# One broadcast DMA in place of two for the route list of a routed expert layer

## The diff under test

SyncE loads the list with one DMA whose source has a leading axis of stride 0 and size 2, where it issued two DMAs of 64 partitions each from the same source. VectorE waits for 16 on `list_in`, not 32.

```diff
@@ -481,8 +481,8 @@
             sp.wait_ge(x1_out, 16 * (G - 1))
             sp.wait_ge(x1_tr, NT)
             sp.wait_ge(entries_out, 16 * NT)
-            for j in range(SIDES):
-                sp.dma_start(lst[j * QT:(j + 1) * QT, :, :].rearrange("p c e -> p (c e)"), route_list.rearrange("(p c) e -> p (c e)", p=QT)).then_inc(list_in, 16)
+            sp.dma_start(lst[:, :, :].rearrange("p c e -> p (c e)"),
+                         route_list.rearrange("(o p c) e -> o p (c e)", o=1, p=QT).broadcast_to((SIDES, QT, 2 * COLS))).then_inc(list_in, 16)
 
             sp.wait_ge(gathered[1], 16)
             for e in range(2, E2):
@@ -1198,7 +1198,7 @@
 
             dve.wait_ge(table_ok, 1)
             first_columns = [column_at(i) for i in range(1, 4)]
-            dve.wait_ge(list_in, 16 * SIDES)
+            dve.wait_ge(list_in, 16)
             for i in range(1, 4):
                 make_ids(i, first_columns[i - 1])
             second, at_second = set_at(1), waits_at(1)
```

## The computation

```python
# 1. block-sparse attention: q, k, v of (2, 8, 768, 64) -> x of (1536, 512)
# 2. a dense mixture of 4 experts on every row
for e in range(4):
    h = np.maximum(x @ w1[e], 0.0)                  # 512 -> 1024
    out += p[:, e:e + 1] * (h @ w2[e])              # 1024 -> 512
# 3. a routed layer of 8 experts: only rows with a positive skip score are computed
do_compute = x @ w_skip > 0
xc = x[do_compute]
logits = xc @ w_gate
e_idx = np.argmax(logits, axis=1)
gate_w = probs[np.arange(len(xc)), e_idx]           # softmax of the logits, at e_idx
for e in range(8):
    mask = e_idx == e
    h = np.maximum(xc[mask] @ v1[e], 0.0)
    y[mask] = gate_w[mask, None] * (h @ v2[e])
out = x.copy(); out[do_compute] = xc + y
```

## Where the time went without the edit

| what | value |
|---|---|
| median of 3 runs | 762.61 us (761.28 to 763.57) |
| profiled execution, its own time | 763.57 us |
| its span in the profile | 761.8 us |
| TensorE matmul busy | 732.8 us, 96% of the span |
| VectorE / ScalarE / GpSimd busy | 288.5 / 204.6 / 67.6 us |
| chain that ended last | PE 93%, DVE 3%, DMA 2% |

### Profiler output for the unedited kernel

How to read it: one execution, slowest core, us unless ns; L and a number is a source line. 1 busy time by engine, 2 the same in 40 slices (tenths; PEclk the granted TensorE clock), 3 DMA queues, 4 the chain that set the end, 5 groups by cost and what they waited for, 6 DMA issues and landing times.

```text
span 761.8 us, 12544 instructions
## 1 busy us (share of the span) xinstructions
PE 732.8 (96%) x4608; PEld 608.0 (80%) x4609; DVE 288.5 (38%) x816; ACT 204.6 (27%) x498; POOL 67.6 (9%) x97
## 2 busy tenths in 40 slices
PE   4699999999999999999999999999999997999997
PEld 4488898988998989989898998989898983344444
DVE  4978674452442212144221214422323235541341
ACT  3745454451331201133120113302020201431330
POOL 2521000000000000000000000000101012322321
PEclk9979999999999999999999999999999999999999
DMA  9885722213311000031100003232020194999100
GB/s 205 197 195 106 144 64 59 49 28 111 108 59 55 1 1 0 0 111 55 55 0 0 0 0 110 80 142 83 8 76 18 66 380 156 344 393 394 71 6 20
DMA packets 76947, 75.22 MB, mean 99 GB/s; under 512 B 54088, under 2 KB 54364, under 8 KB 76512
## 3 DMA queue, kind: packets, MB, share of 16 engines
q1 hardware_dynamic: 74240, 69.92, 29.7%
q0 software_dynamic: 2656, 4.66, 1.9%
HBM read 66.82 MB, written 8.24 MB: 99 GB/s over the span
## 4 chain that ended last, share of the span: by engine, by line
PE 93%; DVE 3%; DMA 2%; issue 1%; ACT 1%; POOL 1%; SPq 0%; DVEq 0%; POOLq 0%
PE ps L1251 24%; PE ps L1253 23%; PE ps L1252 23%; PE ps L1539 7%; PE ps L1516 7%; PE ps L1313 2%; PE ps L1285 1%; PE ps L1436 1%; PE ps L1299 1%; PE ps L1523 1%; PE ps L1264 1%; DMA acc<-stage 1%; PE ps L1426 1%; PE ps L1498 1%; PE ps L1274 1%
## 5 line engine op out<-in xcount | busy, mean ns | idle before, releaser
L1251 PE MATMUL ps<-xt_hi,w_hi 128*128 128x384 f32 (+1 forms) x508 | 172.9, 340 | 0.0
L1253 PE MATMUL ps<-xt_hi,w_lo 128*128 128x384 f32 (+1 forms) x508 | 170.2, 335 | 0.0
L1252 PE MATMUL ps<-xt_lo,w_hi 128*128 128x384 f32 (+1 forms) x508 | 170.0, 335 | 0.0
L720 ACT ACTIVATE h_hi<-ps 128x384 fp32r<-128x384 f32 x128 | 62.9, 492 | 358.4 <-PE ps L1253 358.2
L1251 PE MATMUL ps<-w_hi,h_hi 128*128 128x512 f32 x384 | 151.8, 395 | 0.0
L1253 PE MATMUL ps<-w_hi,h_lo 128*128 128x512 f32 x384 | 149.9, 390 | 0.0
L1252 PE MATMUL ps<-w_lo,h_hi 128*128 128x512 f32 x384 | 149.7, 390 | 0.0
L938 DVE SCALAR_TENSOR_TENSOR h_lo<-ps,h_hi 128x384 fp32r<-128x384 f32 x128 | 71.2, 556 | 166.3 <-ACT h_hi L720 166.1
L1251 PEld LDWEIGHTS ps<-xt_hi,w_hi 128*128 128x128 f32 x508 | 95.4, 188 | 1.7 <-issue 0.8
L1252 PEld LDWEIGHTS ps<-xt_lo,w_hi 128*128 128x128 f32 x508 | 95.5, 188 | 0.5
L1253 PEld LDWEIGHTS ps<-xt_hi,w_lo 128*128 128x128 f32 x508 | 95.4, 188 | 0.0
(11 more groups left out here) (172 smaller groups left out, 599.6 us busy)
## 6 DMA issues: line engine op xcount, KB each, us to landing
sets<-in_moe_w SPq DMA_DIRECT2D x64, 512.0 KB, 5.1
stage<-in_moe_w SPq DMA_DIRECT2D x24, 512.0 KB, 3.8
stage<-in_k SPq DMA_DIRECT2D x16, 192.0 KB, 4.0
acc<-in_v SPq DMA_DIRECT2D x4, 768.0 KB, 6.2
x_rows<-acc SPq DMA_DIRECT2D x4, 768.0 KB, 4.0
out_rows<-acc SPq DMA_DIRECT2D x4, 768.0 KB, 5.4
acc<-in_moe_w POOLq DMA_DIRECT2D x4, 512.0 KB, 4.7
acc<-in_moe_w SPq DMA_DIRECT2D x4, 512.0 KB, 4.5
```

What stands on the lines that cost most here:

```text
L720: nc.scalar.activation(h_hi[:, f, :], ps[:, f % 2, 0:GT], ACT.Relu).then_inc(h_hi_ok, 1)
L1251: mm(dst, a_hi, b_hi, start=start, stop=False)
L1252: mm(dst, a_hi, b_lo, start=False, stop=False)
L1253: return mm(dst, a_lo, b_hi, start=False, stop=stop)
```

## A guess before measuring

TensorE was taken to bound the kernel where the change acts. The sum was 762.61 us minus 0.0 to 0.07 us for the gathered rows; the forecast was 762.5 us, no change, with a range of 761.0 to 764.0 us.

## Measured

Slower: a run takes 0.60% more time than it did.

| | before | after |
|---|---|---|
| median | 762.97 us (761.28 to 763.57, 4 runs) | 767.45 us (766.85 to 768.04, 4 runs) |
| ratio, 95% interval | | 1.0060 (1.0046 to 1.0075) |
| profiled execution, span | 763.57 us, 761.8 us | 767.31 us, 765.5 us |

The account below looks back on a forecast made before the run.

Parts of the forecast that it names:

- The change saves half of 1.17 us of issuing: SyncE's queue: one of two list DMA issues goes, so the wait for the list can lose about 0.6 us.
- The ids come at 644.1 instead of 644.72: VectorE's wait for the list ends near 644.1 us; GpSimd's gather of tile 1 moves from 645.74 to about 645.1.
- strongest way to the other side: List load: stride-0 axis of two uses fewer DMA engines, list about 4 us later; slower by over 0.3% had chance 0.10.
- The load is not on the chain: Chain runs through first tile's layer 2, tile 1's transposes, a VectorE copy and layer 1 at 649.37, without the list load.
- The gathered rows cost TensorE 0.07 us at most: First tile's layer 2 took 3.67 us against 3.60 later without an awaited gather, so at most 0.07 us to win.
- the slower case: Late list delays gather, second tile's weight copy and layer 1 by nearly 4 us: 766.3 us; over 0.3% slower, chance 0.10.

## Afterwards

### Why the prediction was wrong

**What happened.** The kernel went from 762.97 to 767.45 us, because the combined list load ran on 2 of the 16 DMA engines and not on 16. Its source has a leading axis of size 2 in place of 64 plain rows. It took 6.50 us from issue to landing, where the two plain loads were both there 3.04 us after the first issue (641.52 to 644.56). The DMA share while it ran was 0.12, that is 2 of 16, and 2 engines reported a landing where each load of before had 16. The row ids, the gather of tile 1 and TensorE's transposes all hang on that landing.

**Shown to be the number of engines.** With the source plain again but each load cut to 62 rows (2 x 31, so that again only 2 engines can share them; 2 reported for each load) the list was again 6.4 us in coming and the kernel took 766.36 us, against 761.79 for the kernel before beside it and 767.26 for the changed one. By themselves, behind the kernel's work, a load with an axis of 2 took 6.67 us with stride 0 and 6.54 us with a real stride, one with a stride-0 axis of 16 took 2.88 us, and one of 128 plain rows 2.45 us. Neither the doubled reads nor the single DMA is to blame.

**"The change saves half of 1.17 us of issuing."** Right by itself: the one issue took 0.60 us. It was taken for the whole effect on the load.

**"The ids come at 644.1 instead of 644.72."** This is the step that failed: from the shorter issue it reckoned that the row ids, and the gather behind them, would come 0.6 us sooner, and so put the load's own time to landing down as unchanged. For 128 plain rows in one DMA that would have held (2.45 us); for this source it did not. Measured from the first issue, the ids came at 6.66 us instead of 3.20. The time to landing went with the number of engines that shared the rows, and the source pattern in the diff, (2, 64, 384), showed that it would be cut differently. The prediction named this as its strongest way to the other side, and gave a slower time by over 0.3% a chance of 0.10; no row of the profile before could tell the two apart, so the 2 in the new pattern deserved more weight than that.

**"The load is not on the chain."** True, and of no use against a delay. What counts is the slack, the time by which the rows could have come later without holding up TensorE, and the trace of before has it:

```profile
644.68 3.25 PEld L1539 LDWEIGHTS ps<-sets,acc 128*64 128x64 f32 x32 [0.94 <-issue]
...
648.32 0.20 PEld L1498 LDWEIGHTS ps<-ident,acc 128*128 128x128 f32 x2 [0.39 <-DMA acc<-x_rows,id_of]
648.33 0.44 PE L1498 MATMUL ps<-ident,acc 128*128 128x128 f32 x2
```

The weight load of tile 1's transposes had already sat idle for 0.39 us until the gathered rows came, at about 648.3, and the matmuls of the first tile's layer 2 ended at 648.38. So the rows came within 0.1 us of the moment at which they were needed: by these rows an earlier list could buy next to nothing, as forecast, while nearly all of a delay had to be paid. After the change the ids came 3.61 us later against the start of layer 2 (3.62 us behind it in place of 0.01), and the transposes 3.64 us later. TensorE waited 3.59 us for the rows.

**"The gathered rows cost TensorE 0.07 us at most."** This was read from 3.67 us for the first tile's layer 2 against 3.60 for a later one, and those two numbers say nothing of the rows. The timeline has 3.67 us for the later ones too (at 740.58, for one); the chain shows 3.60 where the next step took over before the last matmul's end. What an earlier list would have won was measured in no kernel.

**The size of the slower case, 766.3 us.** It had only the delay, 3.7 us. That the measured 767.45 us lies only 1.2 us above it does not make it the whole account. The second term was missing: after the 3.6 us of idling the granted clock was 0.50, the 1.2 GHz level of TensorE, and layer 1 of tile 1 took 5.72 us (5.28 in a second trace) in place of 3.65. With ten idle matmuls put into the wait, and nothing else altered, it was 3.65 us again at a clock of 1.00, and the kernel took 765.66 us in the median, 1.6 us less than the changed kernel beside it, though its runs (764.47 to 767.61 us) reach up to the other's. So of the 5.8 us which this stage lost in the first trace, 3.6 are the wait, 2.1 the slower layer 1 and 0.25 the transposes at half the clock, less 0.16 won back behind them. The Trainium skill, in TensorE: Matmul & The Clock Gate, in its part on the clock gate, gives half clock and full clock as the only two states. The traces here agree: each entry in their record of the clock is 0.5 or 1.0, and 0.81 or 0.69 is the mean of a stretch in which it changed.

**What stays open.** The stage lost 5.80 us in the first trace and 5.79 in the second, while the medians differ by 4.5 and 5.5 us. The traces come to this stage up to 2.0 us apart, a difference that stood already 160 us into the kernel. The granted clock was not the same in them before that (0.89 and 0.86 over 20 to 40 and 40 to 60 us before, 0.83 and 1.00 after); whether this made the difference is not shown. Nor is it shown how long a wait costs how much of the clock: see the last point of this document.

### What to carry to other kernels

Before two DMAs are joined into one through a broadcast or split axis, look at the slowest axis that the joined pattern will have: a source whose slowest axis was 2, 4, 8 or 16 ran on that many DMA engines here, one of 128 on 16 and one of 62 on 2, though the destination had 128 partitions in all but the last. Here 2 engines instead of 16 cost 3.5 us of landing time to save 0.6 us of issuing. If the slowest axis would be 2, two DMAs are the better form of those tried. An axis of 2 further in does no such harm: the weight loads that have one behind their 128 rows (L414) ran on 16 engines in the trace of before, by their landing reports. And when a load is off the chain, work out its slack before trusting that: where it is under 0.1 us, as here, being off the chain says only that an earlier load wins nothing. A wait of 3.2 to 4.3 us on TensorE was paid a second time in its clock in all three traces that had one with nothing else for it to do.

### What the runs showed of the hardware that was not expected

- Each DMA engine that takes part in a load adds one small packet to it. The profile's count of packets under 512 B therefore tells how many engines a load had: 32, 2 and 8 of them beside the same 128 rows in the kernel before, the changed one and the one with four cut loads, and 100 of 1,760 packets for the fourteen loads of seven forms.
- One engine took 0.068 us in the mean for a row of 1,536 B (from 6.67 us at 64 rows to 2.88 at 8); 2 engines gave 44 GB/s over 4.2 us.
- A source of 16 times the same 8 rows cost 0.43 us more than 128 plain rows, with 16 engines in both (2.88 against 2.45 us).
- The length of a wait did not set what the clock cost. TensorE kept its full clock over 1.49 us of idling behind ten small matmuls. After waits of 3.20, 3.59 and 4.27 us (the four cut loads and the two traces of the changed kernel) layer 1 of tile 1 took 4.93, 5.72 and 5.28 us, at a mean clock of 0.73, 0.63 and 0.69. The clock fell to half at 648.60 us, inside the wait, in the first trace of the changed kernel; in the other two it fell 0.27 and 0.93 us after TensorE had gone back to work, and in the last of them the transposes still ran at the full rate (0.45 us for two).
